# One of two one-hot matrices of the slot table's inversion written by the Pool instead of VectorE

### What is the reference?

```python
scores = scale * np.matmul(q, k.transpose(0, 1, 3, 2))          # 4 x 8 heads, 576 rows, 64 wide
scores = np.where(scores >= scores.max(-1) - tau, scores, -1e9)
x = softmax(scores) @ v                                         # -> 2304 tokens x 512
...
noisy = x @ w_gate + np.log1p(np.exp(x @ w_noise)) * noise      # 8 experts
top2 = np.argpartition(-noisy, 2, axis=1)[:, :2]
for e in range(8):
    for k in range(2):
        mask = top2[:, k] == e
        out[mask] += top2_w[mask, k, None] * (np.maximum(x[mask] @ w1[e], 0.0) @ w2[e])
...
y = ((out @ w1g) * (out @ w2g) @ w3) @ w_out                    # gated layer
```

### What does the change do?

In each of the 36 steps the block matrix `oh_blk` is written by the Pool, with the same operation; `oh_lo` stays on VectorE. The Pool's part has a semaphore of its own, `blk_done`, on which TensorE waits as well as on `hot_done`. The Pool begins when `units_known` is signalled, which is behind the last of the values that it reads, and waits for a free buffer with a wait that stands alone (a semaphore instruction follows it). Its wait for `slots_known`, behind the loop, takes the same form.

```diff
+        blk_done = m.sem("r_blk_done")
...
-            pool.wait_ge(slots_known, 1)
+            pool.wait_ge(units_known, 1)
+            for n in range(INV):
+                c, t = n % 2, n // 2
+                if n >= OH:
+                    wait_alone(pool, inv_done, n - OH + 1, keep.passed)
+                nc.gpsimd.tensor_scalar(oh_blk[n % OH][:], iota_lo[:, 0:LW], slot_blk[c][:, t:t + 1],
+                                        dest1[c][:, t:t + 1], ALU.is_equal, ALU.mult).then_inc(blk_done, 1)
+
+            wait_alone(pool, slots_known, 1, keep.passed)
...
                 pe.wait_ge(hot_done, n + 1)
+                pe.wait_ge(blk_done, n + 1)
                 nc.tensor.matmul(ps[:, 3, 0:LW], oh_lo[n % OH][:], oh_blk[n % OH][:],
                                  start=(n == 0), stop=(n == INV - 1)).then_inc(inv_done, 1)
...
-                v.tensor_scalar(oh_lo[n % OH][:], iota_lo[:], slot_lo[c][:, t:t + 1], None, ALU.is_equal)
-                v.tensor_scalar(oh_blk[n % OH][:], iota_lo[:, 0:LW], slot_blk[c][:, t:t + 1], dest1[c][:, t:t + 1],
-                                ALU.is_equal, ALU.mult).then_inc(hot_done, 1)
+                v.tensor_scalar(oh_lo[n % OH][:], iota_lo[:], slot_lo[c][:, t:t + 1], None, ALU.is_equal)\
+                    .then_inc(hot_done, 1)
```

### What did one profiled run look like?

One profiled execution on the slowest core, in us unless ns is written; L12 is line 12 of the kernel. 1 busy time (PEld: TensorE's weight loads), 2 busy tenths in 40 slices (PEclk: granted clock), 3 DMA queues, 4 the chain that ended last, 5 costly groups with the idle time before them and its releaser, 6 DMA issues. The chain is left out here.

```text
span 1329.4 us, 23577 instructions
## 1 busy us (share of the span) xinstructions
PE 1271.9 (96%) x8240; PEld 1184.1 (89%) x8240; DVE 564.0 (42%) x1150; ACT 563.1 (42%) x1133; POOL 318.9 (24%) x308
## 2 busy tenths in 40 slices
PE   6999999999999997999999999999984999999999
PEld 6999999999998986989989898998964999999998
DVE  5888878788886474212112121221205212312311
ACT  4666666666665702433333333333324222212221
POOL 1001001101100302446545454554444000000000
PEclk9999999999999997999999999999996999999999
DMA  3234324312222336432323433232326011020100
GB/s 66 50 83 107 82 68 112 92 44 58 71 49 68 99 107 199 154 122 100 126 89 116 166 106 129 88 126 105 109 94 222 9 64 56 16 71 28 43 24 24
DMA packets 128685, 117.71 MB, mean 89 GB/s; under 512 B 84816, under 2 KB 94032, under 8 KB 128656
## 3 DMA queue, kind: packets, MB, share of 16 engines
q1 hardware_dynamic: 121856, 95.03, 23.1%
q0 software_dynamic: 6800, 22.29, 5.1%
HBM read 95.27 MB, written 22.02 MB: 88 GB/s over the span
## 5 line engine op out<-in xcount | busy, mean ns | idle before, releaser
L328 PE MATMUL ps<-v_one,pT 128*128 128x96 f32 x1600 | 201.9, 273 | 0.5
L328 PEld LDWEIGHTS ps<-v_one,pT 128*128 128x128 f32 x1600 | 193.0, 192 | 3.5 <-issue 3.4
L984 POOL TENSOR_TENSOR e_w_lo<-k_w_raw,e_w_hi 128x512 fp32r<-128x512 f32 (+1 forms) x97 | 160.8, 1674 | 76.7 <-ACT e_w_hi L1055 75.8
L1036 PE MATMUL ps<-e_xT_hi,e_w_hi 128*128 128x320 f32 x512 | 158.9, 310 | 0.2 <-issue 0.2
L1036 PE MATMUL ps<-e_xT_lo,e_w_hi 128*128 128x320 f32 x512 | 158.8, 310 | 0.0
L1036 PE MATMUL ps<-e_xT_hi,e_w_lo 128*128 128x320 f32 x512 | 158.8, 310 | 0.0
L1109 DVE SCALAR_TENSOR_TENSOR e_hT_lo<-ps,e_hT_hi 128x320 fp32r<-128x320 f32 x128 | 62.4, 492 | 199.8 <-ACT e_hT_hi L1076 190.3
L454 DVE SCALAR_TENSOR_TENSOR prob<-ps,bias_thr,expo 128x576 f32<-128x576 f32 x160 | 130.3, 815 | 26.1 <-ACT expo L388 20.0
L1251 PE MATMUL ps<-g_xT_hi,g_w_hi 128*128 128x384 f32 x384 | 129.9, 338 | 3.5 <-DVE g_g_sb L1354 2.1
L395 ACT ACTIVATE pT<-ps 128x512 f32<-128x512 f32 x160 | 95.6, 598 | 86.8 <-PE ps L315 86.8
L442 DVE TENSOR_REDUCE row_max<-ps 128x1 f32<-128x576 f32 x160 | 120.6, 754 | 26.2 <-PE ps L304 24.0
(11 more groups left out here) (186 smaller groups left out, 2415.0 us busy)
## 6 DMA issues: line engine op xcount, KB each, us to landing
k_w_raw<-in_moe_w SPq DMA_DIRECT2D x18, 2048.0 KB
k_dup<-in_k SPq DMA_DIRECT2D x64, 128.0 KB, 2.3
g_y_rows<-y_scratch SPq DMA_DIRECT2D x10, 768.0 KB, 6.0
k_raw<-x_scratch SPq DMA_DIRECT2D x18, 256.0 KB, 2.8
out<-g_o_sb SPq DMA_DIRECT2D x18, 256.0 KB, 2.0
q_nat<-in_q SPq DMA_DIRECT2D x32, 128.0 KB, 2.2
v_one<-in_v SPq DMA_DIRECT2D x32, 128.0 KB, 2.2
x_scratch<-e_x_rows SPq DMA_DIRECT2D x16, 256.0 KB, 2.3
```

The costliest lines, as they stand in the source:

```text
L328: last = nc.tensor.matmul(o_ps[:, j * VW:(j + 1) * VW], pT[n % 2][:, kt, :], v_one[i][:, kt, :], start=(kt == 0), stop=(kt == QT - 1))
L984: nc.gpsimd.tensor_tensor(lo[:, c, :], raw[:, c, :], as_f32(hi[:, c, :]), ALU.subtract).then_inc(lo_sem, 1)
L1036: last = nc.tensor.matmul(ps[:, 2 * (f % 2) + half, 0:HALF], w[:, c, f * P:(f + 1) * P], x[:, c, cols], start=(c == 0 and r == 0), stop=(c ...
```

### How fast was the old version?

| what | value |
|---|---|
| median of the timed runs | 1333.76 us |
| span of the profiled execution | 1329.4 us |
| TensorE matmul busy | 1271.9 us (96%) |
| TensorE weight load busy | 1184.1 us (89%) |
| VectorE busy | 564.0 us (42%) |
| ScalarE busy | 563.1 us (42%) |
| Pool busy | 318.9 us (24%) |
| one-hot products (line 714), first to last start | 487.2 to 507.2 us |
| `oh_lo` on VectorE (line 880), 36 times, median | 282 ns |
| `oh_blk` on VectorE (line 881), 36 times, median | 325 ns |

### What was predicted before the run?

The prediction took TensorE to bound the loop at 0.57 us a step, with VectorE ahead and the Pool keeping pace. About 0 us gain and 0 to +0.3 us cost on 1333.76 us gave 1334.0 us, range 1330.0 to 1341.0 us.

### Did it help?

The edit hardly moved the run time (+0.36%).

| | us |
|---|---|
| before, median of 6 runs | 1332.61 |
| after, median of 6 runs | 1337.54 (1334.47 to 1338.80) |
| ratio | 1.0036, 95% interval 1.0023 to 1.0049 |
| span of the profiled execution, before and after | 1329.4 and 1337.0 |

A forecast was written before the change was run, and what follows sets the result against it.

The forecast's parts named there:

- VectorE's work lay off the path: In the 36-step loop TensorE alone sets 0.57 us a step; taking about half of VectorE's work out gains about 0 us.
- the condition: In the 36-step loop, whether the Pool keeps pace: its step of 0.4 to 0.5 us must stay under TensorE's 0.57 us.
- the size of the Pool's step: The Pool's time per loop step: 0.27 to 0.39 us for 96 columns plus about 0.1 us, so 0.4 to 0.5 us.
- the cast and the copy: Pool instructions of 320 columns (452 ns) and 5 columns (191 ns), giving 0.27 us for the loop's 96 columns.
- the subtraction: A Pool instruction of 512 columns in 1274 ns, by which the loop's 96 columns come to 0.39 us.
- the same sum: The loss if the Pool sets the loop's pace: 36 steps times the excess over 0.57 us; 0.70 us gives 4.7 us.
- the case against the forecast: In the loop the Pool, slowed by VectorE, sets the pace: 4.7 us lost, about 1338.5 us; slower by over 0.3%: chance 0.27.
- The strongest way to the other side: VectorE's writing slows the Pool 1.8 times in the loop, 0.39 to 0.70 us a step: 4.7 us lost, about 1338.5 us.
- The waits that stand alone and the signals: In each of the Pool's loop steps, an estimated extra of about 0.1 us.
- Start and end of the loop: The beginning and the end of the 36-step loop may each cost some 0.1 us.

### Why was the prediction right on the loop and wrong on the Pool?

**The cause, first.** The change made the kernel 4.9 us slower because the Pool needs 0.69 us for a block matrix, two of them 1.38 us, in a loop that TensorE turns in 1.14 us for two steps. The Pool was busy for 25.01 of the 25.81 us that the loop then lasted; the loop had lasted 20.90 us. With the Pool writing only every second matrix the kernel took 1331.92 us beside 1331.83 us without the change, and with the Pool's instruction shortened to 0.55 us by leaving the multiplication to VectorE 1332.12 us beside 1331.83 us: in both, TensorE's weight loads for two steps, a pair, come 1.14 us apart again.

**Right: VectorE's work lay off the path, and relieving it brings nothing.** The prediction argued that TensorE sets the period of 1.14 us, since the period stays the same after VectorE has written its last matrix. With one quarter of VectorE's 72 matrices taken over by the Pool, and the Pool in time, the kernel stayed at a ratio of 0.9998 (0.9989 to 1.0006), and VectorE only waited longer for a free buffer, 0.42 us instead of 0.18 us a pair.

**Right: the condition.** The test was whether the Pool stays under 0.57 us a step. It did with the shorter instruction, 0.55 us, and cost nothing; it did not with 0.70 us.

**Wrong: the size of the Pool's step.** The step that failed is the price read from other Pool instructions: 0.27 us by the cast and the copy, 0.39 us by the subtraction, and 0.4 to 0.5 us with waits and signals. The estimate of 0.27 us was good for what it measured: a copy of 96 columns by itself took 262 ns. But the compare and multiply with two scalars from memory took 694 ns by itself, 2.6 times the copy. Both parts of the estimate were too small for it: a column came to 3.5 ns instead of 0.83 ns, and what does not depend on the columns to some 354 ns instead of 190 ns (from widths of 48 and 96 columns). The copy did not price this instruction, and the two-input subtraction, taken as the upper price, was no bound. With 0.70 us in the same sum the loss would have been 36 × 0.13 = 4.7 us, and 4.9 us were measured; so the forecast of about no change failed by this one term. The range (1330.0 to 1341.0 us) held the result only because it reached up to the case against the forecast, which had been given the smaller chance.

**The strongest way to the other side had the number and not the reason, and that was luck.** The prediction's case against itself named 0.70 us a step and 1338.5 us (1337.54 us were measured), but by 0.39 us slowed 1.8 times by VectorE writing beside it: a price too low times a slowing too high. The same instruction beside an idle VectorE took 694 ns, and the last ones of the changed loop, after VectorE had finished, 0.68 us. The 1.8 came from four subtractions of the last stage, 2307 ns in their mean before and 1780 ns after, in a stage that the change doesn't touch. The company of VectorE costs little here: the mean was 707 ns in the changed loop, and 796 ns where VectorE wrote three of the four matrices of each pair.

**Small terms.** The waits that stand alone and the signals were put at 0.1 us a step; no run shows such a term in the Pool's step. From the start of the first matrix on the Pool to the end of the last it is 25.0 us (487.97 to 512.97), all of it busy, and 25.0 / 36 = 0.694 us a step: the price of the instruction alone. Start and end of the loop were put at 0.1 us each and took 0.61 and 0.19 us: the Pool's first matrix lasted 0.89 us, and the first pair can't begin without it.

The Trainium skill, "GPSIMD Engine Reference", section "Engine selection", advises VectorE for elementwise work and calls the Pool about half as fast with two inputs and roughly at line rate with one. The trace agrees with the advice and, for this instruction at this width, not with the second figure: it has one tensor as input, with two scalars from memory, and took the Pool 694 ns where VectorE took 325 ns, 2.1 times as long.

### What carries over to other kernels?

Before work is moved to an idle engine, ask first whether the engine that is relieved is waited for at all; here VectorE waited for TensorE, so nothing could be won, and the Pool's pace could only lose. Price a Pool instruction by one with the same operations and the same kind of scalars: a copy of the same width came out 2.6 times too cheap. In a loop whose pace another engine sets, an instruction is free as long as it stays under the period and costs its excess in every step beyond it: 0.55 us cost nothing measurable, and 0.69 us cost 4.9 us over 36 steps of 0.57 us.

### What did the runs show that was not expected?

Of the 694 ns of the Pool's compare and multiply on 96 columns some 354 ns don't depend on the columns (an estimate from 48 and 96 columns), far above the 189 ns of its smallest copy (5 columns); and a column costs it 3.5 ns, where a copy needs 0.8 ns ((262 − 189) / 91). A second operation with a scalar from memory costs the Pool 177 ns, where VectorE's matrix with two operations and 96 columns takes 325 ns in all.

The slowing by VectorE is uneven. In the changed loop the Pool's instructions last 0.68 and 0.72 us in turn: 0.68 us where VectorE's matrix begins 0.17 us behind the Pool's start, as much as without VectorE, and 0.72 us where VectorE is already writing then. With the Pool writing only every second matrix, most last 0.80 us. That the Pool waits ahead of each of these is not why, as the one place shows where two of them stand side by side:

```profile
493.02 0.68 POOL L657 TENSOR_SCALAR r_oh_blk<-r_iota_lo,r_slot_blk,r_dest 128x96 f32<-128x96 f32 x1 [0.71 <-PE ps L725]
493.40 0.40 DVE L891 TENSOR_SCALAR r_oh_lo<-r_iota_lo,r_slot_lo 128x128 f32<-128x128 f32 x1 [0.42 <-PE ps L725]
493.60 0.33 DVE L893 TENSOR_SCALAR r_oh_blk<-r_iota_lo,r_slot_blk,r_dest 128x96 f32<-128x96 f32 x1
493.80 0.80 POOL L657 TENSOR_SCALAR r_oh_blk<-r_iota_lo,r_slot_blk,r_dest 128x96 f32<-128x96 f32 x1
```

The first waited 0.71 us and lasted 0.68 us, with VectorE silent for its first 0.38 us (there VectorE's matrix took 0.40 us instead of 0.28); the second began without a wait, while VectorE was writing, and lasted 0.80 us. So these rows point to what VectorE does while the Pool's instruction begins; no run varied that alone, and by what rule the two engines meet stays open.
